# A two-layer MLP chain on one core: streamed tensors placed 64 bytes past a multiple of 2048, and 18 matmuls behind the last product

### Which function is being tuned?

```python
# x (2, 4096, 192); per head a softmax over 7 taps, then a causal convolution
out = np.einsum('hk,bskhg->bshg', w, x_unf)          # -> (8192, 192)
# first MLP, w_in (192, 2048), w_out (2048, 192)
h = x @ w_in
relu6 = np.clip(h + 3.0, 0.0, 6.0)
g = h * relu6 / 6.0
x = g @ w_out
# second MLP, same sizes
h = x @ w_in
g = np.where(h > 0.0, h, np.exp(np.minimum(h, 0.0)) - 1.0)
y = g @ w_out
```

### Which lines change?

A tensor `pad` of 64 bytes per partition is allocated behind the weights, the staging buffers and the sums of the convolution, and ahead of in_hi, in_lo, hidden, g_hi and g_lo. Those, and all that is allocated after them, move by 64 bytes; a `filler` of 1280 bytes that stands ahead of the weights is in both kernels. Behind the last product, TensorE issues 18 more whole-array matmuls into the banks of h_ps[0], which nothing reads any more: six with 384 columns, six with 504, and six with 512 that begin at column 8 of g_hi. Nothing waits for them.

```diff
--- before.py
+++ after.py
@@ -95,6 +95,7 @@
         conv_b = sb("conv_b", [2 * DB, TOK])
 
 
+        sb("pad", [P, 16])
         in_hi_a = [sb(f"in_hi_a{m}", [DA, TOK], F32R) for m in range(2)]
         in_lo_a = [sb(f"in_lo_a{m}", [DA, TOK], F32R) for m in range(2)]
         in_hi_b = [sb(f"in_hi_b{m}", [2 * DB, TOK], F32R) for m in range(2)]
@@ -849,6 +850,12 @@
                                               x[:, g % PARTS, c * TOK:(c + 1) * TOK], start=False,
                                               stop=x is g_lo and c == 1)
                 mm.then_inc(parts_used, 1)
+
+                pe.wait_ge(g_ready, LAST2 + GROUPS - 1)
+                for first, n in ((0, 384), (0, 504), (8, TOK)):
+                    for c in range(6):
+                        nc.tensor.matmul(h_ps[0][:, c % 2 * TOK:c % 2 * TOK + n], wout_hi_a[m][:, c, :],
+                                         g_hi[:, 0, first:first + n], start=True, stop=True)
 
             def both_products(m, base, g, src, load, low, om, obase, og, acc, oload):
```

### Where does the old version spend its time?

The page is one execution under the profiler, slowest core; times in us unless marked ns, Lnnn a source line. Parts: engine busy times, 40 slices in busy tenths (PEclk is TensorE's granted clock), DMA queues, the critical chain, the costliest instruction groups (busy, mean ns, idle before and its releaser), DMA issues.

```text
span 1117.4 us, 24067 instructions
## 1 busy us (share of the span) xinstructions
PE 1112.0 (100%) x9732; PEld 1014.9 (91%) x9732; DVE 899.8 (81%) x966; ACT 633.1 (57%) x688; POOL 40.4 (4%) x39
## 2 busy tenths in 40 slices
PE   9999999999999999999999999999999999999998
PEld 8999999999999999999999999999999999999997
DVE  8897888878888787887878878788787887876776
ACT  7765655555555555555555555465555655546544
POOL 5332000000000000000000000000000000000000
PEclk9999999999999999999999999999999999999999
DMA  4310010100101001010010100001000010000000
GB/s 179 108 55 1 1 34 0 33 0 0 33 0 33 0 0 33 0 33 0 0 33 0 33 0 4 29 0 33 0 27 6 0 33 0 10 5 11 6 2 29
DMA packets 10664, 22.48 MB, mean 20 GB/s; under 512 B 1424, under 2 KB 1424, under 8 KB 10640
## 3 DMA queue, kind: packets, MB, share of 16 engines
q1 hardware_dynamic: 10496, 22.12, 6.0%
q10 hardware_dynamic: 144, 0.01, 0.0%
HBM read 15.83 MB, written 6.29 MB: 20 GB/s over the span
## 4 chain that ended last, share of the span: by engine, by line
PE 99%; DMA 0%; ACT 0%; issue 0%; DVE 0%
PE h_ps L753 31%; PE acc_a L767 31%; PE acc_b L775 21%; PE h_ps L760 16%; PE h_ps L788 0%; PE h_ps L929 0%; DMA taps<-tap_w 0%; PE acc_a L929 0%; PE acc_a L848 0%; PE acc_a L822 0%; PE acc_b L830 0%; PE acc_b L842 0%; PE acc_a L823 0%; PE acc_b L824 0%; PE acc_a L829 0%; ACT out_a L477 0%
## 5 line engine op out<-in xcount | busy, mean ns | idle before, releaser
L358 ACT CAST g_hi<-hidden 128x1024 fp32r<-128x1024 f32 x254 | 267.3, 1052 | 351.0 <-DVE hidden L589 238.0
L610 DVE TENSOR_TENSOR g_lo<-hidden,g_hi 128x1024 fp32r<-128x1024 f32 x254 | 310.8, 1224 | 126.5 <-ACT g_hi L358 126.4
L753 PE MATMUL h_ps<-in_hi_a,win_hi_a 64*128 64x512 f32 x1012 | 390.8, 386 | 0.0
L767 PE MATMUL acc_a<-g_hi,wout_hi_a 64*128 64x512 f32 x1012 | 390.8, 386 | 0.0
L767 PE MATMUL acc_a<-g_hi,wout_lo_a 64*128 64x512 f32 x1012 | 390.8, 386 | 0.0
L753 PE MATMUL h_ps<-in_hi_a,win_lo_a 64*128 64x512 f32 x1012 | 390.8, 386 | 0.0
L753 PE MATMUL h_ps<-in_lo_a,win_hi_a 64*128 64x512 f32 x1012 | 390.7, 386 | 0.0
L775 PE MATMUL acc_b<-g_hi,wout_b 64*128 64x512 f32 x1012 | 350.4, 386 | 0.0
L767 PE MATMUL acc_a<-g_lo,wout_hi_a 64*128 64x512 f32 x1012 | 310.1, 386 | 0.0
L775 PE MATMUL acc_b<-g_lo,wout_b 64*128 64x512 f32 x1012 | 310.1, 386 | 0.0
L584 DVE SCALAR_TENSOR_TENSOR hidden<-hidden,h_ps 128x1024 f32<-128x1024 f32 x126 | 153.8, 1221 | 59.9 <-ACT hidden L348 59.7
(11 more groups left out here) (119 smaller groups left out, 1216.7 us busy)
## 6 DMA issues: line engine op xcount, KB each, us to landing
xwin_a<-x_win SPq DMA_DIRECT2D x16, 259.0 KB, 2.7
raw_in<-w_in SPq DMA_DIRECT2D x8, 512.0 KB, 3.7
out_t<-out_a SPq DMA_DIRECT2D x16, 256.0 KB, 2.9
xwin_b<-x_win SPq DMA_DIRECT2D x15, 259.0 KB, 3.0
raw_out<-w_out SPq DMA_DIRECT2D x8, 384.0 KB, 3.6
out_t<-out_b SPq DMA_DIRECT2D x16, 128.0 KB, 2.3
xnext_b<-x_win SPq DMA_DIRECT2D x1, 259.0 KB, 4.2
taps<-tap_w ACTq DMA_DIRECT2D x1, 7.0 KB, 2.7
```

What stands on the lines that cost most here:

```text
L358: nc.scalar.copy(g_hi[:, g % PARTS, :], hidden[:, g % 2, :]).then_inc(hi_ready, 1)
L610: nc.vector.tensor_tensor(g_lo[:, g % PARTS, :], hidden[:, g % 2, :], g_hi[:, g % PARTS, :].bitcast(F32), ALU.subtract).then_inc(lo_ready, 1)
L753: return nc.tensor.matmul(bank(g, c), w[HALVES[r], columns(g, c)], x[HALVES[r], :], start=start, stop=c == 0 and r == 1 and term == 2)
L767: return nc.tensor.matmul(acc_a[acc][:, :], w[HALVES[r], g * CPG + c, :], x[HALVES[r], g % PARTS, c * TOK:(c + 1) * TOK], start=g == 0 and ...
```

### What were the times without the change?

| | |
|---|---|
| time, median of 3 runs | 1119.78 us (1119.65 to 1119.88) |
| profiled execution | span 1117.4 us from the first to the last instruction (a time of its own for this execution is not recorded) |
| granted TensorE clock | 1.000 over the span |
| TensorE matmul | 1112.0 us busy, 9732 instructions |
| TensorE weight load | 1014.9 us busy (overlaps the matmuls) |
| VectorE | 899.8 us busy (81%) |
| ScalarE | 633.1 us busy (57%) |
| chain that ended last | PE 99% |
| DMA | 22.48 MB, mean 20 GB/s |

### What was expected?

The prediction took TensorE to bound the kernel all the way. It summed 1119.8 us before, 0 for the shift and 0.2 for the 18 matmuls to 1120.0 us, range 1112 to 1145 us.

### Did it help?

Run time went up by 0.95%.

| | before | after |
|---|---|---|
| time, median | 1119.72 us (1118.66 to 1119.88) | 1130.20 us (1129.57 to 1130.26) |
| ratio | | 1.0095, 95% interval 1.0081 to 1.0110 |
| span of the profiled execution | 1117.4 us | 1128.4 us |
| granted TensorE clock | 1.000 | 1.0 |
| step of a pair of matmuls, steady part | 226.67 ns (544.0 cycles of 2.4 GHz) | 228.89 ns (549.3 cycles) |

The account below looks back on a forecast made before the run.

Parts of the forecast that it names:

- the likeliest case: All streams moved 64 bytes: no price for the new start, 0 us; within 0.2% was given 0.46.
- TensorE bounds the kernel, and each pair counts 4866 times: Whole span: TensorE busy 1112.0 of 1117.4 us; 4866 pairs at 0.227 us make about 1104 us.
- The strongest slower case: Steady part: running over a 2048-byte multiple costs 6.75 ns a pair, 33 us, 1153 us; slower by over 0.2%: 0.34.
- The faster case: Steady part: old start costs the 13.5 ns, the shift removes part, down to 1054 us; faster by over 0.2%: 0.20.
- the 13.5 ns beyond the columns: Steady part: each pair takes 0.227 us against 0.213 us for 512 columns alone; no row names the cause.
- The 18 matmuls cost 0 to 0.3 us: Behind the last product: 3.7 us of matmuls beside out_a's copy and store, adding 0 to 0.3 us.

### Why the range held and the likeliest case did not

The main cause of the 10.5 us: in float32r, the time of a matmul with 512 columns depends on how its stream lies in SBUF relative to the weights that are loaded beside it, modulo 256 bytes. The pad moved the streams by 64 bytes and left the weights; each pair of side-by-side matmuls then steps by 228.89 ns instead of 226.67, and 4866 x 2.22 ns = 10.8 us. Moving weights and streams together by the same 64 bytes gave 1119.24 us, the time of the kernel before; moving the weights alone by 64 bytes, with the streams left at multiples of 2048, gave 1130.25 us.

- **TensorE bounds the kernel, and each pair counts 4866 times: right.** This made an unexplained 2.2 ns visible as 0.95%. TensorE stayed busy for the whole span, at an unchanged clock.
- **The range, 1112 to 1145 us: held by luck.** No case behind it gave a price between 0 and 33 us. The slower case was worked out as 1153 us and the faster as 1054 us, both outside the range, so 1130.2 us fell into a gap that nothing had filled. The same pad with 128 or 192 bytes took 1146.91 or 1151.34 us, outside it.
- **A shift by 64 bytes costs nothing, the likeliest case: wrong.** This term of the sum was put at 0 us and is 10.8 us. The step that failed was the argument behind it: rows that show only one placement show no price, and from that no price was taken as likeliest. The pad alone, with no matmuls behind, took 1129.81 us.
- **The strongest slower case, a stream that pays once for running over a multiple of 2048 bytes, 6.75 ns and 1153 us: right in direction, wrong in mechanism, three times too large.** With weights and streams 512 bytes further back every stream runs over such a multiple, and the kernel took 1119.36 us. Its size did exist, for another distance: a pad of 192 bytes cost 6.67 ns a pair and took 1151.34 us.
- **The faster case, that the old placement costs part of the 13.5 ns beyond the columns: wrong for every placement tried.** No placement of 512 float32r columns stepped below 226.67 ns. In bfloat16 the same 512 columns step by 215.8 ns, so some 11 of these ns come with float32r, whatever the placement.
- **The 18 matmuls cost 0 to 0.3 us: right.** Alone they gave 1119.41 us against 1119.36; they run beside the last copy and the store.

The Trainium skill, on its page "TensorE: Matmul & The Clock Gate", section "Step-by-step: what each phase is for", says that TensorE has two independent read ports and that loading the next weights takes no read bandwidth from the running matmul. For bfloat16 the runs agree: 215.8 ns wherever weights and streams lie. For float32r they do not fit it: moving only the weights by 64 bytes raised the step from 226.7 to 228.9 ns, while moving weights and streams together left it at 226.7, and the measurement decides.

The Trainium skill, in the section "Wait — 56ns, not 53.3ns?" of the same page, gives a fixed price of about 2.5 ns a matmul beyond the columns. In bfloat16 the trace agrees (215.8 - 213.3 = 2.5 ns); in float32r it shows 13.3 at the best placement.

What stays open is the mechanism. That the reading of the next weights and of the stream meet in some shared part of SBUF fits the dependence on their distance, the patterns into which the steps lock, and the absence in bfloat16 with half the bytes and shorter weight loads. It is argued and not shown. Against its simplest form, fewer weight columns did not make the step shorter. Nor does it say by itself why streams of 384 columns pay nothing for a start 64 bytes on (173.3 ns either way), or why a change between streams at different distances costs several unsettled steps. That last cost is measured: moving only the two streams of the output product took 1136.21 us, more than moving all, because each half of the array changes between unmoved and moved streams every nine or ten matmuls and needs four or five slower steps each time (232 to 234 ns in the mean).

### What carries over to other kernels?

Where TensorE is the bound and its operands are float32r, allocate the streamed tensors at the same place as the weights modulo 256 bytes, and both at a multiple of 64 bytes. In the whole kernel 0 and 256 bytes apart were free, 64 cost 0.95%, 128 2.45%, 192 2.87%; 512 apart was free in matmuls set apart behind the last product. Check it after every new small tensor that is allocated between them: a pad can cost 32 us of 1119 without one instruction added. All this is for streams of some 500 columns. A multiple of 2048 is not needed, and what is free in bfloat16 says nothing about float32r. To price a placement, put blocks of equal matmuls behind the last product, with a dozen ahead of those that count, and read the step from the starts; those prices held in the whole kernel to 0.7 us where all streams moved together. Where a half of the array changes often between streams at different distances, the settled steps are too low a price (1125 us by them, 1136.21 measured): read the first steps after each change too.

### What did the hardware show unexpectedly?

- The price of a distance has a sign: streams 64 bytes past the weights' place cost 2.2 ns a matmul, 64 bytes short of it 6.7 ns.
- Steps lock into patterns. A block of 512 columns that came after shorter ones, with weights and streams aligned, needed some ten matmuls (a first step of 284 ns, then 224 to 236) to settle at 226.7.
- The step is not linear in the columns: from the aligned start 504 step by 226.7 ns as 512 do, 496 by 223.3 and 448 by 202.7 (16.7, 16.7 and 16.0 ns beyond the columns), while 512, 384 and 256 take exactly their columns plus 13.3 ns.
- Weights and streams both 4 bytes on step by 237.8 ns, the dearest placement measured, at a distance of 0.
- A smaller shift is not a cheaper one: streams 16 bytes past the weights' place stepped by 231.7 ns and 32 bytes past it by 232.7, against 228.9 at 64 bytes.
- A stream of 384 columns pays nothing for a start 64 bytes on (173.3 ns from column 0 and from 16), one of 496 pays 3.4 ns (223.3 and 226.7).
- The two halves of the array keep their own pace: with one of two side-by-side streams moved by 64 bytes, one half stepped by 226.7 ns and the other by 228.8.
- A fall of the weight loads' busy time from 1014.9 to about 920 us says nothing of the time: it came with 1119.4 us and with 1130.2 us alike.
